# Two buffers for q, longer DMA rows, and the seams between three phases rearranged in one attention-and-MLP kernel

### What does this kernel compute?

```python
def sm_attn(qq, kk, vv):
    s = scale * np.matmul(qq, kk.transpose(0, 1, 3, 2))
    s = s - np.max(s, axis=-1, keepdims=True)
    a = np.exp(s)
    a = a / (np.sum(a, axis=-1, keepdims=True) + 1e-09)
    return np.matmul(a, vv)
p_packed = sm_attn(p, k, v)
out = sm_attn(q, p_packed, p_packed)
...
rms = np.sqrt(np.mean(x * x, axis=-1, keepdims=True) + 1e-06)
xn = x / rms * rms_g
g = xn @ w_gate
silu = g * (1.0 / (1.0 + np.exp(-g)))
y = silu * (xn @ w_val) @ w_out
...
h = y @ w_in
out = (h * (1.0 / (1.0 + np.exp(-1.702 * h)))) @ w_out2
```

### What does the change do?

- q has two buffers in turn and is loaded two steps ahead; loops over attention steps take two at a time.
- The input arrays are laid out on the host so that one partition's part of a load is contiguous in DRAM: 9216 B for q, 4608 B for half of k, 8192 B for v (2304, 2304 and 2048 B before).
- The first softmax times v ("p1") goes head by head: 80 matmuls with 32 rows of output and 64 columns each, where there were 40 with 64 rows and 128 columns, half of which went unused.
- For batch 0, x is computed in step 4, the total in step 5, the refinement and scaling run on GpSimd in step 6, chunks 0 and 1 are multiplied in steps 6 and 7, chunks 2 to 5 in the MLP's first half.
- The last batch's transposes of a, their copies and store, are done in the MLP's first half (f = 8 and 9).
- The last two products of the gated MLP, their copies and store are done in the second MLP's first steps.
- There is one block for all three phases instead of three.

```diff
-        def load_q(b):
-            sp.dma_start(q_sb[:, :, :], qT[b, :, :, :].rearrange("g p s -> p g s")).then_inc(q_in, 16)
+        def load_q(b, turn):
+            sp.dma_start(q_sb[turn][:, :, :], qT[b, :, :, :]).then_inc(q_in[turn], 16)
...
-        def step(b, ahead, chunks=()):
-            if ahead >= 1:
+        def step(b, ahead, turn, chunks=()):
+            if ahead >= 2:
                 sp.wait_ge(s2_done, NT2 * b + NT2)
-                load_q(b + 1)
-            if ahead >= 2:
+                load_q(b + 2, turn)
                 sp.wait_ge(p1_done, b + 2)
                 load_v(b + 2)
...
-        step(B - 4, 3, (0,))
-        step(B - 3, 2, (1, 2))
-        step(B - 2, 1, (3, 4))
-        step(B - 1, 0, (5,))
+        step(B - 4, 3, 0, (0, 1))
+        step(B - 3, 2, 1, (2, 3))
+        step(B - 2, 1, 0, (4, 5))
...
             for Q in range(NQ):
                 for c in range(NC):
-                    for r in range(2):
+                    for j in range(4):
                         n = chunk(c)
-                        g = 2 * Q + r
-                        last = nc.tensor.matmul(ps[P1_BANK][D * r:D * r + D, Q * P:Q * P + P],
-                                                a1T[0:n, c, g * D:g * D + D], v_sb[0:n, c, g * P:g * P + P],
+                        rows, head = slice(NP * j, NP * j + NP), 4 * Q + j
+                        last = nc.tensor.matmul(ps[P1_BANK][rows, Q * D:Q * D + D],
+                                                a1T[0:n, c, head * NP:head * NP + NP],
+                                                v_sb[0:n, c, head * D:head * D + D],
                                                 start=(c == 0), stop=(c == NC - 1))
...
-            if ahead == 0:
+            if x0:
                 pe.wait_ge(s.a_in[0], 16)
                 pe.wait_ge(s.pk_in, 16)
-                scale.x(pe, 0, 0, range(G), X0_BANKS)
+                scale.x(pe, 0, 0, (0, 1), X0_BANKS)
+            if total0:
+                scale.total(pe, 0, SS0_BANK)
+            s2(b, 2, turn)
...
+            if ahead == 0:
+
                 pe.wait_ge(s.pkg_in, 64)
-                for c in range(2):
-                    pe.wait_ge(s.squared, 2 * c + 2)
-                    folded.up(pe, 0, c, M0_BANKS[2 * c:2 * c + 2])
-                scale.total(pe, 0, SS0_BANK)
...
+                pe.wait_ge(s.mean_done, 1)
+                folded.up(pe, 0, chunk, M0_BANKS[chunk])
+                return
...
-        step(B - 2, 1)
-        step(B - 1, 0)
+        step(B - 4, B // 2 - 2, 3, 0, x0=True)
+        step(B - 3, B // 2 - 2, 2, 1, total0=True)
+        step(B - 2, B // 2 - 1, 1, 0, chunk=0)
+        step(B - 1, B // 2 - 1, 0, 1, chunk=1)
...
+    FRESH = Slots(start=2, chunk={0: 2, 1: 3, 4: 4, 6: 5}, x=(2, 3), total=5, inverse=6, refine=7, scale=8, split=9)
...
+    LATE_AT = {8: (0, 1), 9: (2,)}
...
@@ second MLP, TensorE @@
         def step(i, first, last):
             tok2.wait_split(pe, i)
+            if first:
+                left.all_read(pe)
             for f in range(F):
                 if first and 2 * f + 1 >= ready:
                     pe.wait_ge(late_lo, 2 * f + 2 - ready)
                 up(i, f)
+                if first and f < LAG:
+                    left.down(pe, f)
```

More of the change, by code:

```diff
@@ L1 @@
+from collections import namedtuple
 from contextlib import ExitStack
@@ L224, in lo @@
                                      ALU.subtract).then_inc(s.m_lo, 1)
+Slots = namedtuple("Slots", "start chunk x total inverse refine scale split")
 def load_pkg(eng, s, pkgd, b):
@@ L290, in tile, with attention @@
         return self.part(u, part * BANK + k * P, part * BANK + k * P + P)
-def attention(nc, ctx, s, scale, folded, qT, kT, v, pT, gain, w_gv, aTd, pkd, pkgd, ps):
-    B, G, _, S = qT.shape
+def attention(nc, ctx, s, scale, folded, qT, kT, v, v_rest, pT, gain, w_gv, aTd, pkd, pkgd, ps):
+    B, _, G, S = qT.shape
     NP = pT.shape[-1]
@@ L331, in attention @@
     T2_BANKS = (0, 1, 2)
[L333 to L338, removed]
+    X0_BANKS = [ps[i] for i in (5, 6, 3, 4)]
+    SS0_BANK = ps[6]
+    M0_BANKS = ([ps[3], ps[4]], [ps[6], ps[7]])
+    X0_AT, TOTAL0_AT = B - 4, B - 3
+    q_in, k_in, v_in, p_in = [sem("q_in0"), sem("q_in1")], [sem("k_in0"), sem("k_in1")], sem("v_in"), [sem("p_in0"), sem("p_in1")]
     v_in_rest = sem("v_in_rest")
@@ L436, in step @@
                 store_pkg(b + 1)
[L437 to L441, removed]
+                store_aT(b)
+        with sp.Fori(0, X0_AT // 2) as t:
+            step(2 * t, 3, 0)
+            step(2 * t + 1, 3, 1)
         sp.wait_ge(s.a_stored, 32)
@@ L474, in front_pkg, with step @@
             last.then_inc(pkg_done, 1)
-        def step(b, ahead):
+        def step(b, ahead, x0=False, refine0=False):
+            if refine0:
+                scale.refine(pool, nc.gpsimd, 0)
             if ahead == 0:
-                scale.add(pool, 0, 0)
-                scale.add(pool, 0, 1)
-                scale.add_last(pool, 0)
+                scale.split_lo(pool, 0, 0)
             for j in range(NT2 - 1):
@@ L484, in step, with copy_aT, copy_last, scalar @@
                 nc.gpsimd.tensor_tensor(e, e, r, ALU.mult).then_inc(a2_pool, 1)
+            if x0:
+                scale.add(pool, 0, 0)
+                scale.add(pool, 0, 1)
+                scale.add_last(pool, 0)
+            if refine0:
+                scale.scale(pool, nc.gpsimd, 0, 0)
             if ahead >= 1:
                 front_pkg(b + 1)
-            else:
-                scale.split_lo(pool, 0, 0)
         front_pkg(0, first=True)
-        with pool.Fori(0, B - 1) as b:
-            step(b, 1)
-        step(B - 1, 0)
-    @block.scalar
-    def _(act):
+        with pool.Fori(0, X0_AT) as b:
+            step(b, 3)
+        step(X0_AT, 3, x0=True)
+        step(B - 3, 2)
+        step(B - 2, 1, refine0=True)
+        step(B - 1, 0)
+    def copy_aT(act, b, j, bank):
+        cs, n = unit2(j)
+        m = P * (len(cs) - 1) + n
+        act.wait_ge(t2_done, NT2 * b + j + 1)
+        if j == 0:
+            act.wait_ge(s.a_stored, 16 * b + 16)
+        src = bank[:, 0:NQ * m].rearrange("p (q n) -> p q n", n=m)
+        nc.scalar.activation(aT[:, :, 2 * P * j:2 * P * j + m], src, ACT.Copy).then_inc(aT_done, 1)
+    def copy_last(act, j, bank):
+        copy_aT(act, B - 1, j, bank)
+    def scalar(act):
         def front_exp(b, Q):
@@ L524, in back_exp, with step @@
             nc.scalar.activation(e, e, ACT.Exp, scale=SCALE).then_inc(exp2_done, 1)
[L526 to L535, removed]
+        def step(b, ahead, x0=False, root0=False, chunk=None):
+            if ahead == 0:
+                scale.split_hi(act, 0, 0)
             back_exp(b, 0)
@@ L538, in step @@
                 front_a1T(b + 1)
-            else:
-                scale.square(act, 1, range(G), X0_BANKS)
+            if x0:
+                scale.square(act, 0, 0, X0_BANKS)
             back_exp(b, 1)
             back_exp(b, 2)
-            if ahead == 0:
-                for n in range(4):
-                    folded.hi(act, 0, n // 2, n % 2, M0_BANKS[n])
+            if root0:
                 scale.root(act, 0)
[L547 to L556, removed]
+            if x0:
+                scale.square(act, 0, 1, X0_BANKS)
             if ahead >= 1:
+                for j in range(NT2):
+                    copy_aT(act, b, j, ps[T2_BANKS[j]])
                 front_pkT(b + 1)
@@ L561, in step @@
                 front_exp(b + 2, 1)
+            if chunk is not None:
+                for Q in range(NQ):
+                    folded.hi(act, 0, chunk, Q, M0_BANKS[chunk][Q])
         act.dma_start(aT[0:1, 0, 0:16], qT[0, 0, 0:1, 0:16]).then_inc(s.a_stored, 16)
@@ L570, in _, with vector @@
         front_exp(1, 1)
-        with act.Fori(0, B - 2) as b:
-            step(b, 2)
-        step(B - 2, 1)
-        step(B - 1, 0)
-    @block.vector
-    def _(dve):
+        with act.Fori(0, X0_AT) as b:
+            step(b, 3)
+        step(X0_AT, 3, x0=True)
+        step(TOTAL0_AT, 2, root0=True)
+        step(B - 2, 1, chunk=0)
+        step(B - 1, 0, chunk=1)
+    def vector(dve):
         nc.vector.memset(pk_diag[:, :, :], 0.0).then_inc(zero_diag, 1)
@@ L630, in back_sum, with step @@
             nc.vector.reciprocal(inv2[0:n, at, :], sum2e[0:n, at, :]).then_inc(inv2_done, 1)
-        def step(b, ahead):
+        def step(b, ahead, total0=False, chunk=None):
             if ahead >= 1:
@@ L636, in step @@
             back_sub(b, 1)
+            if total0:
+                scale.mean(dve, 0, SS0_BANK)
             back_sum(b, 0)
@@ L648, in step @@
                 front_max(b + 2, 1)
[L649 to L652, removed]
+            if total0:
                 scale.inverse(dve, 0)
[L654 to L657, removed]
+            if chunk is not None:
+                for Q in range(NQ):
+                    folded.lo(dve, 0, chunk, Q, M0_BANKS[chunk][Q])
```

(271 more changed lines are left out.)

264 lines of the change are left out of this document (130 added, 134 removed).

### Where does the old version spend its time?

One profiled execution on the slowest core, in us unless ns is written; L12 is line 12 of the kernel. 1 busy time (PEld: TensorE's weight loads), 2 busy tenths in 40 slices (PEclk: granted clock), 3 DMA queues, 4 the chain that ended last, 5 costly groups with the idle time before them and its releaser, 6 DMA issues. The chain is left out here.

```text
span 1637.4 us, 26068 instructions
## 1 busy us (share of the span) xinstructions
PE 1600.7 (98%) x10080; PEld 1366.4 (83%) x10080; DVE 554.1 (34%) x1032; ACT 582.2 (36%) x1155; POOL 511.1 (31%) x518
## 2 busy tenths in 40 slices
PE   7887999999999999999999999999999999999999
PEld 5665989898989889898988888888888888888887
DVE  4765454545444444444421212112121212121211
ACT  3445544444444444444443222222222222222222
POOL 1214523232332323334556222222222222222221
PEclk9998999999999999999999999999999999999999
DMA  8994100000000000011322100101010101010000
GB/s 261 314 335 162 57 23 15 19 25 22 25 15 25 22 25 22 25 47 34 96 83 65 33 20 0 51 0 51 0 51 0 51 0 51 0 51 0 26 1 26
DMA packets 61355, 87.10 MB, mean 53 GB/s; under 512 B 18562, under 2 KB 31874, under 8 KB 60546
## 3 DMA queue, kind: packets, MB, share of 16 engines
q1 hardware_dynamic: 61312, 86.53, 16.1%
q10 hardware_dynamic: 2, 0.00, 0.0%
HBM read 61.87 MB, written 24.64 MB: 53 GB/s over the span
## 5 line engine op out<-in xcount | busy, mean ns | idle before, releaser
L1030 PEld LDWEIGHTS ps<-h_part,w_rest 128*128 128x128 f32 x2304 | 313.2, 188 | 50.3 <-issue 48.3
L1160 POOL TENSOR_TENSOR h_part<-hid,h_part 128x512 fp32r<-128x512 f32 x144 | 188.5, 1309 | 530.5 <-ACT h_part L1187 530.5
L1017 PE MATMUL ps<-a_part,m_part 128*128 128x288 f32 x2304 | 338.0, 296 | 8.8 <-PEq L1302 6.6
L1030 PE MATMUL ps<-h_part,w_rest 128*128 128x288 f32 x2304 | 344.9, 299 | 0.0
L1017 PEld LDWEIGHTS ps<-a_part,m_part 128*128 128x128 f32 x2304 | 315.7, 189 | 13.8 <-issue 9.1
L1217 DVE TENSOR_TENSOR hid<-hid,ps 128x512 f32<-128x512 f32 x144 | 99.1, 688 | 612.8 <-ACT hid L1178 612.8
L899 POOL TENSOR_TENSOR h_part<-hid,h_part 128x288 fp32r<-128x288 f32 x192 | 158.7, 826 | 440.5 <-ACT h_part L938 440.4
L1178 ACT ACTIVATE hid<-ps 128x512 f32<-128x512 f32 x144 | 86.1, 598 | 427.1 <-PE ps L1248 427.1
L983 DVE TENSOR_TENSOR hid<-hid,ps 128x288 f32<-128x288 f32 x192 | 86.7, 451 | 293.4 <-ACT hid L936 293.1
L938 ACT ACTIVATE h_part<-hid 128x288 fp32r<-128x288 f32 x192 | 85.3, 444 | 207.3 <-DVE hid L986 207.3
L1256 PE MATMUL ps<-w_third,h_part 128*128 128x512 f32 x648 | 155.1, 391 | 0.8
(11 more groups left out here) (92 smaller groups left out, 1279.0 us busy)
## 6 DMA issues: line engine op xcount, KB each, us to landing
k_sb<-kT SPq DMA_DIRECT2D x16, 576.0 KB, 4.6
q_sb<-qT SPq DMA_DIRECT2D x8, 1152.0 KB, 7.0
yT<-y_out SPq DMA_DIRECT2D x16, 576.0 KB, 3.0
x_raw<-yT SPq DMA_DIRECT2D x9, 1024.0 KB, 6.9
v_sb<-v SPq DMA_DIRECT2D x8, 1024.0 KB, 8.0
stage<-w SPq DMA_DIRECT2D x32, 256.0 KB, 2.9
out<-o_out SPq DMA_DIRECT2D x8, 1024.0 KB, 4.9
w_gv<-w_gv SPq DMA_DIRECT2D x6, 1024.0 KB, 8.1
```

Of the source, the lines that this page charges most:

```text
L1017: last = nc.tensor.matmul(bank, s.m_part[:, c, w, Q, at:at + P], s.a_part[:, h, a, Q, 0:N], start=(Q == 0 and j == 0), stop=(Q == NQ - 1 a ...
L1030: last = nc.tensor.matmul(y_ps[:, k, 0:N], w_rest[:, f, at:at + P], h_part[:, f % R, h, 0:N], start=(f == 0 and j == 0), stop=(f == F - 1 ...
L1160: nc.gpsimd.tensor_tensor(h_part[:, f % R, 1, :], hid[:, f % R, :], h_part[:, f % R, 0, :].bitcast(F32), ALU.subtract).then_inc(h_lo, 1)
```

### How fast was the old version?

| what | value |
| --- | --- |
| time, median of 3 runs | 1643.93 us (1640.99 to 1645.73) |
| profiled execution | 1639.17 us, its span 1637.4 us |
| PE busy (matmuls) | 1600.7 us, 98% of the span |
| DVE, ACT, POOL busy | 554.1, 582.2, 511.1 us |
| data moved | 87.10 MB, of them 46.23 MB from 0 to 200 us |
| packets | 61355, 18562 of them under 512 B, 31874 under 2 KB, 60546 under 8 KB |
| DMA, 80 to 100 us | share 0.98, 321 GB/s |
| last attention step | first score matmul at 122.64 us, score matmuls 4.83 us in all, last quotient on VectorE from 132.77 to 133.77 us, last matmul ends at 137.98 us |
| gated MLP | first matmul at 144.54 us |
| second MLP, first product (L1248) | 1.7 us of idle time ahead of it, released by L1235 |
| one chunk of folded weights (16 matmuls) | 1.09 us on PE |

### Faster or slower?

About level: a run takes 0.2% less time than it did.

| | before | after |
| --- | --- | --- |
| median of 20 runs | 1643.48 us (1638.61 to 1649.54) | 1640.25 us (1637.70 to 1643.08) |
| ratio of after to before | | 0.998, 95% interval 0.9971 to 0.9988 |
| profiled execution, its span | 1639.17, 1637.4 us | 1641.75, 1640.0 us |

The change is a small gain, 3.2 us by the medians, and the time lies outside the forecast range; it is a change within 0.3%, to which the forecast gave a chance of 0.05. One caution for all that is read from the two traces: the profiled execution of before was 4.3 us quicker than its median and that of after 1.5 us slower than its own, so the traces differ by +2.6 us where the medians differ by -3.2 us.

A forecast was written before the change was run, and what follows sets the result against it. Nearly all of the run was taken as TensorE-bound, with 36.7 us idle. Waits for q 9, first seam 9, second seam 1.5 and small gaps 0.5 sum to 20 us, so 1624 us, range 1615 to 1634.

The forecast's parts named there:

- kept, only moved: Seam behind the attention: all 12.2 us of TensorE work there is kept and only moved; about 9 us come back.
- the slower case: First softmax times v: 72 ns for each of 80 matmuls gives 1647 us, higher if moved loads keep DMA late; slower 0.02.
- The waits for q: Attention: 7.2 us of waits and two score groups slowed 1.6 us each; 9 of 10.4 us come back.
- 10%: DMA engines in the attention: long packets should free some 10% of DMA time.
- The seam between attention and gated MLP: Last step's first score matmul to the MLP's first: 9.7 us of gaps, 3 us lost to clock; about 9 us back.
- The wait for VectorE's split of chunk 1: First seam: VectorE evicts chunk 1 11.1 plus 1.3 us into the step; TensorE has only 7.7 us to do before.
- 3 to 5 us stay idle or slow: First seam: what remains lost because of the new wait for chunk 1, while about 9 us come back.
- The seam between the two MLPs: Second seam: 1.5 us of its 1.7 us come back.
- First softmax times v: Attention: 40 matmuls in 2.87 us become 80 of half the columns, 2.4 to 3.7 us, taken as no change.
- the feared case: First softmax times v: each of 80 matmuls costs 72 ns, a step grows 2.9 us, 23 us in eight, 1647 us.

### Why the forecast of 20 us came to 3

**The main cause: two waits on the DMA queue, worth 16 to 17 us together.** All loads and stores here but one are issued by SyncE, in order. First, the change computes batch 0's x (a product of attention weights and packed rows, needed for the RMS norm) in attention step 4 instead of step 7, and issues x's inputs at the head of step 4's loads; SyncE is then still busy with step 3's list, so TensorE waits 8.5 us, and the matmuls behind it run slow for 2.2 us more (1.24, 1.97 and 2.54 us for 0.71, 1.09 and 1.73). Second, it loads two chunks of weights (2 MB) in step 4, where there was one, ahead of the store of aT, the transposed attention weights; that store then takes 11.6 us to land. ScalarE waits 7.7 us for it, TensorE 5.9 us behind ScalarE, and the next scores take 6.48 us for 3.84. Together 19.2 us. With x's inputs issued one step earlier the kernel took 1632.19 us, with the store of aT ahead of the weights 1634.33 us, with both 1624.15 us, against 1640.25 us as changed and 1643.48 us before. That is the cause shown by removal, not by argument: without the two waits the change is worth 19 us by the medians, with them 3.

**The step that failed** is that all moved work was "kept, only moved", at no cost where it went: steps 4 to 6 were charged nothing for it. The forecast priced what stood in the last step and at the seam behind it, and mentioned late loads only as an aside to the slower case, without a time. It asked when TensorE would be free to do x, and not when SyncE would get to issue x's inputs. The trace of the kernel before had that answer: the load of pk_c came 6.5 us after TensorE began step 4 and took 4.5 us to land, so x's inputs are there some 11 us into the step. TensorE reaches x 4.9 us into it, which gives an estimated wait of 6 us; it was 8.5. It also had a sign of the second wait: ScalarE stood 4.9 us for the store of aT in step 5, hidden behind TensorE's wait for q.

**The waits for q (9 us forecast): right in mechanism.** A second buffer and longer rows were to free TensorE from waiting for q. In the trace after no matmul waits for q, where 7.2 us stood before, and step 4 starts 5.5 us earlier. With both waits above removed, the last attention step starts at 116.08 us for 122.64, with 2.5 us of moved work done ahead of it: 9.1 us gained, by all causes together and net of a 3.4 us wait for v. The DMA engines move 341 GB/s at a share of 0.98 from 40 to 60 us, where before it was 317 at 0.97: 348 against 327 at full share, 6% and not 10%. How much is due to the long rows and how much to the second q buffer was not taken apart.

**The seam between attention and gated MLP (9 us forecast): half of it.** From the last step's first score matmul to the first x matmul of the MLP's second half, before took 67.7 us and after 60.9; 2.5 us of that are work moved to earlier steps (0.74, 0.72 and 1.09 us), so 4.3 us were won, and 4.9 with both waits removed (60.3 us). The wait for VectorE's split of chunk 1 was foreseen and measured 4.5 us. Not foreseen were three more gaps behind it (1.2, 0.5 and 1.0 us) and the slow groups: 5.67 us for 4.86, 1.78 for 1.05, 1.80 for 1.09. The first of these is a trail of the earlier waits, since it took 4.86 with them removed. The term was "3 to 5 us stay idle or slow"; some 9 us did.

**The seam between the two MLPs (1.5 us): right.** The 1.7 us wait is gone; after's lag behind before shrinks from 4.1 us (790.86 against 786.77 for the same product of the gated MLP) to 2.2 us (857.90 against 855.66 for the second MLP's first down product).

**First softmax times v (no change): near in time, wrong in size and reason.** It was put at 2.4 to 3.7 us, as long as the old form, and takes 1.73; the feared case, 72 ns for each of 80, is far off: 22 ns. The time hardly moved for another reason, and that is luck: the saved 1.13 us of a step turn into a wait for VectorE. With the old form put back into the kernel without the two waits, most full-speed steps are as long as with the new one, 12.89 us; only step 4, where TensorE has x to do as well, grows by 0.8 us. The new form is worth 1 to 3 us in all (1624.15 against 1627.18 us), not resolved by the intervals, and by the traces most of it arises up to the end of step 1, part of that through the clock.

That the kernel without the two waits took 1624.15 us, the forecast time, is partly chance: the seam gave half of its term, and by the traces it is 15.7 us below before (1621.7 against 1637.4), not 20: 9.1 up to the last step, 4.9 at the first seam and 1.8 at the second. The median of before lies 4 us above its trace, which no trace here explains.

### What carries over to other kernels?

When work is moved earlier, follow its inputs back to the engine that issues them: an issuing engine that works in order can be several microseconds behind the consumer (4 to 7 us here), and that lag is the price. Look for waits that a longer wait hides: they come out when the longer one is removed. In one in-order queue, put what someone waits for (a small store that frees a buffer) ahead of bulk loads that nobody needs soon. A saving on the busiest engine inside a steady loop is worth only the distance to the next engine's chain, here 0 of 1.13 us in three of the steps, and 0.8 us in the step where the busiest engine had more to do.

### What did the runs show of the hardware?

- Four 32-column tiles side by side went faster than forecast: 80 float32 matmuls of 128 rows by 64 columns took 1.73 us, 22 ns each, where 40 of the double width took 2.86 us, 72 ns each.
- After an idle stretch of 8.5 us the next groups ran at little more than half their rate (1.97 us for 1.09). The granted clock was 0.50 at the end of the stretch (82.0 to 85.8 us), 0.54 while TensorE worked from 85.8 to 91.3, and 1.00 from there to 96.0. After 5.9 us idle the scores took 6.48 us for 3.84, at 0.56. The Trainium skill ("TensorE: Matmul & The Clock Gate", "What's actually happening") has two clock states, 1.2 and 2.4 GHz, the lower one after idleness; the traces agree.
- Issuing is not free: in the attention of the kernel after SyncE took 0.3 to 1.4 us for each transfer, and 2.5 to 3.0 us for the four 16 KB stores of a step.
